# First expert layer of MoE1: w1 streamed per tile from DRAM and used as the stationary operand

## The diff under test

All w1 is no longer kept. SP reads the expert of each tile from `tile_e` and loads that expert's w1 (1 MB) from DRAM into one of two places (`w1t`) in the SP queue, the load for tile i + 2 when `hidden(i)` is done. In `hidden`, the operands change sides: 128x128 blocks of w1 are the stationary operand and `xT` (128 columns) is the moving one, so that 16 matmuls give the hidden layer already transposed. ACT's relu copy writes it straight to `hT`, which has two places now. The eight transposes, `hb`, and DVE's copies to `hT` are gone. The loops over tiles are unrolled by two for the two places, in PE, ACT and SP. The eight loads of w1 between the unit loads of stage 1 are gone.

```diff
-        w1s = region_b[:, 0:E * KD * F].rearrange("p (e k f) -> p e k f", e=E, k=KD)
+        w1t = region_b[:, 0:2 * KD * F].rearrange("p (u k f) -> p u k f", u=2, k=KD)
...
                     load_unit(b, q)
-                    if q % 3 == 0 and n_w1 < E:
-
-                        sp.dma_start(w1s[:, n_w1, :, :], A["moe_w1"][n_w1].rearrange("(k p) f -> p k f", p=P)
-                                     ).then_inc(s_w1, 16)
-                        n_w1 += 1
...
+            def load_w1(i, u):
+                e = sp.value_load(tile_e[0:1, bass.ds(i, 1)], min_val=0, max_val=E - 1)
+                sp.dma_start(w1t[:, u, :, :], A["moe_w1"][bass.ds(e, 1), :, :].rearrange("a (k p) f -> p (a k) f", p=P)
+                             ).then_inc(s_w1[u], 16)
...
+            sp.wait_ge(s_te, 1)
+            for i in range(2):
+                load_w1(i, i)
...
+            with sp.Fori(0, (NT - 3) // 2 - 1) as j:
+                for u in range(2):
+
+                    n_b = sp.snap(after(4 * j + 2 * u + 6))
+                    n_l = sp.snap(2 * j + u + 4)
+                    sp.wait_ge(s_b, n_b)
+                    load_w1(n_l, u)
+                    store_y(2 * j + u + 1)
...
-            def hidden(i):
-                e = pe.value_load(tile_e[0:1, bass.ds(i, 1)], min_val=0, max_val=E - 1)
+            def hidden(i, u, n, first=False):
+
+                pe.wait_ge(s_w1[u], 16 * (n + 1))
                 pe.wait_ge(s_xT, after(i + 1))
-                pe.wait_ge(s_hb, after(2 * i))
+                if not first:
+                    pe.wait_ge(s_hT, after(2 * i - 2))
                 for h in range(2):
-                    for k in range(KD):
-                        last = pe.matmul(ps[:, 1 + h, :], xT[:, k * P:(k + 1) * P],
-                                         w1s[:, bass.ds(e, 1), k, h * 512:(h + 1) * 512].rearrange("p a f -> p (a f)"),
-                                         start=(k == 0), stop=(k == 1))
+                    for f in range(4):
+                        for k in range(KD):
+                            last = pe.matmul(ps[:, 1 + 2 * u + h, f * P:(f + 1) * P],
+                                             w1t[:, u, k, (4 * h + f) * P:(4 * h + f + 1) * P],
+                                             xT[:, k * P:(k + 1) * P], start=(k == 0), stop=(k == 1))
                     last.then_inc(s_b, 1)
...
-            def hidden_transpose(i):
...
+            def tile_step(i, u, n):
+                hidden(i, u, n)
                 tile_transpose(i + 1)
                 result_transpose(i - 2)
-                result(i - 1, i - 2)
-                hidden_transpose(i)
+                result(i - 1, 1 - u, i - 2)
...
-                    act.wait_ge(s_ct, after(2 * i))
-                    act.activation(hb[:, h * 512:(h + 1) * 512], ps[:, 1 + h, :], ACT.Relu).then_inc(s_hb, 1)
+                    if h == 0 and not isinstance(i, int):
+                        act.wait_ge(s_dd, after(i - 1))
+                    act.activation(hT[:, u, h * 512:(h + 1) * 512], ps[:, 1 + 2 * u + h, :], ACT.Relu
+                                   ).then_inc(s_hT, 1)
...
-            def copy_hT(i):
-                for h in range(2):
-                    v.wait_ge(s_ct, after(2 * i + h + 1))
-                    v.wait_ge(s_dd, after(i))
-                    v.tensor_copy(hT[:, h * 512:(h + 1) * 512], ps[:, 3 + h, :]).then_inc(s_hT, 1)
```

More of the change, by code:

```diff
@@ L421, in build @@
         s_zst = sem("stage1_stored")
-        s_w1 = sem("w1_in")
+        s_w1 = [sem(f"w1_of_tile_in{u}") for u in range(2)]
+        s_te = sem("experts_of_tiles")
         s_zt = [sem(f"zt_in{q}") for q in range(10)]
@@ L740, in _, with store_y @@
             sp.dma_start(gates[1:1 + TP * GC, :].rearrange("(p c) a -> p (c a)", c=GC), gbuf[0:TP, :]).then_inc(s_gst, 16)
-            with sp.Fori(0, NT - 1) as i:
+            def load_w1(i, u):
+                e = sp.value_load(tile_e[0:1, bass.ds(i, 1)], min_val=0, max_val=E - 1)
+                sp.dma_start(w1t[:, u, :, :], A["moe_w1"][bass.ds(e, 1), :, :].rearrange("a (k p) f -> p (a k) f", p=P)
+                             ).then_inc(s_w1[u], 16)
+            def store_y(i):
                 row_y = sp.snap(i * P)
@@ L746, in _ @@
                 sp.dma_start(rows2[bass.ds(row_y, P), :], yr).then_inc(s_yst, 16)
-            sp.wait_ge(s_yr, after(2 * NT))
-            sp.dma_start(rows2[(NT - 1) * P:NT * P, :], yr).then_inc(s_yst, 16)
+            sp.wait_ge(s_te, 1)
+            for i in range(2):
+                load_w1(i, i)
+            for i in range(2):
+                n_b = sp.snap(after(2 * i + 2))
+                sp.wait_ge(s_b, n_b)
+                load_w1(i + 2, i)
+            store_y(0)
+            with sp.Fori(0, (NT - 3) // 2 - 1) as j:
+                for u in range(2):
+                    n_b = sp.snap(after(4 * j + 2 * u + 6))
+                    n_l = sp.snap(2 * j + u + 4)
+                    sp.wait_ge(s_b, n_b)
+                    load_w1(n_l, u)
+                    store_y(2 * j + u + 1)
+            sp.wait_ge(s_b, after(2 * (NT - 3) + 2))
+            load_w1(NT - 1, 0)
+            for i in range(NT - 4, NT):
+                sp.wait_ge(s_yr, after(2 * i + 2))
+                sp.dma_start(rows2[i * P:(i + 1) * P, :], yr).then_inc(s_yst, 16)
             sp.wait_ge(s_yst, after(16 * NT))
@@ L978, in tile_transpose, with result @@
                 last.then_inc(s_a, 1)
-            def hidden(i):
-                e = pe.value_load(tile_e[0:1, bass.ds(i, 1)], min_val=0, max_val=E - 1)
+            def hidden(i, u, n, first=False):
+                pe.wait_ge(s_w1[u], 16 * (n + 1))
                 pe.wait_ge(s_xT, after(i + 1))
-                pe.wait_ge(s_hb, after(2 * i))
+                if not first:
+                    pe.wait_ge(s_hT, after(2 * i - 2))
                 for h in range(2):
-                    for k in range(KD):
-                        last = pe.matmul(ps[:, 1 + h, :], xT[:, k * P:(k + 1) * P],
-                                         w1s[:, bass.ds(e, 1), k, h * 512:(h + 1) * 512].rearrange("p a f -> p (a f)"),
-                                         start=(k == 0), stop=(k == 1))
-                    last.then_inc(s_b, 1)
-            def hidden_transpose(i):
[L992 to L1000, removed]
+                    for f in range(4):
[3 more added lines that the diff above has]
+                                             xT[:, k * P:(k + 1) * P], start=(k == 0), stop=(k == 1))
+                    last.then_inc(s_b, 1)
+            def result(i, u, logits_of=None):
                 e = pe.value_load(tile_e[0:1, bass.ds(i, 1)], min_val=0, max_val=E - 1)
@@ L1005, in result @@
                 for k in range(KF):
-                    last = pe.matmul(ps[:, 5, 0:D], hT[:, k * P:(k + 1) * P],
+                    last = pe.matmul(ps[:, 5, 0:D], hT[:, u, k * P:(k + 1) * P],
                                      w2s[:, bass.ds(e, 1), k, :].rearrange("p a f -> p (a f)"),
@@ L1030, in _ @@
             tile_transpose(0)
-            pe.wait_ge(s_w1, 16 * E)
-            hidden(0)
+            hidden(0, 0, 0, first=True)
             tile_transpose(1)
-            hidden_transpose(0)
+            hidden(1, 1, 0, first=True)
+            tile_transpose(2)
             pe.wait_ge(s_w2, 16 * E)
[L1036 to L1041, removed]
+            result(0, 0)
+            def tile_step(i, u, n):
+                hidden(i, u, n)
                 tile_transpose(i + 1)
                 result_transpose(i - 2)
-                result(i - 1, i - 2)
-                hidden_transpose(i)
+                result(i - 1, 1 - u, i - 2)
+            with pe.Fori(0, (NT - 3) // 2) as j:
+                for u in range(2):
+                    tile_step(2 * j + u + 2, u, j + 1)
+            tile_step(NT - 1, 0, (NT - 1) // 2)
             result_transpose(NT - 2)
-            result(NT - 1, NT - 2)
+            result(NT - 1, 0, NT - 2)
             result_transpose(NT - 1)
@@ L1208, in copy_y @@
                 act.activation(yr[:, 0:D], ps[:, 5, 0:D], ACT.Copy, scale=tail[:, 0:1]).then_inc(s_yr, 1)
[L1210 to L1213, removed]
+            copy_hidden(0, 0)
+            copy_hidden(1, 1)
+            copy_y(0)
+            with act.Fori(0, (NT - 3) // 2) as j:
+                for u in range(2):
+                    copy_hidden(2 * j + u + 2, u)
+                    copy_y(2 * j + u + 1)
+            act.wait_ge(s_dd, after(NT - 2))
+            copy_hidden(NT - 1, 0)
+            copy_y(NT - 2)
             copy_y(NT - 1)
@@ L1380, in _ @@
             link(v.tensor_reduce(val[:, :], ct, AX.X, ALU.add))
[L1381 removed]
+            v.tensor_scalar(tile_e[:, :], val[:, :], float(E - 1), None, ALU.min).then_inc(s_te, 1)
+            v.wait_ge(s_te, 1)
             v.wait_ge(s_rst, 16 * NCK)
```

13 lines of the change are left out of this document (3 added, 10 removed).

## What the kernel has to compute

```python
# 1. spectral mixing: x [4, 2496, 256] -> rfft over the sequence -> complex 256x256 mix,
#    bias, soft threshold -> irfft; the result is read as 9984 rows of 256
# 2. MoE1: N, D, E, F = 9984, 256, 8, 1024
logits = x @ w_gate + modality_bias[modality_id]
e_idx = argmax(logits, axis=1)                  # one expert for each row
for e in range(E):
    h = maximum(x[e_idx == e] @ w1[e], 0)       # w1[e]: 256 x 1024
    out[e_idx == e] = gate_w * (h @ w2[e])      # w2[e]: 1024 x 256
# 3. MoE2: the same network with other weights, and an assignment in which
#    every expert takes exactly N/E = 1248 rows
```

## The kernel as it stood

| | |
|---|---|
| time, median of 3 runs | 2176.13 us (2165.04 to 2185.15) |
| the profiled execution's own time | given only as its span: 2225.9 us |
| mean granted TensorE clock in it | 0.896 of 2.4 GHz |
| TensorE busy | 1968.7 us of the span |
| MoE1's loop over tiles in it | from 571.7 to about 1290 us |

### Its profile

One profiled execution on the slowest core, in us unless ns is written; L12 is line 12 of the kernel. 1 busy time (PEld: TensorE's weight loads), 2 busy tenths in 40 slices (PEclk: granted clock), 3 DMA queues, 4 the chain that ended last, 5 costly groups with the idle time before them and its releaser, 6 DMA issues.

```text
span 2225.9 us, 33947 instructions
## 1 busy us (share of the span) xinstructions
PE 1968.7 (88%) x10486; PEld 1407.6 (63%) x10487; DVE 826.7 (37%) x2218; ACT 415.3 (19%) x897; POOL 408.4 (18%) x435
## 2 busy tenths in 40 slices
PE   4379999985999999999999943988998979898988
PEld 1179886762677777777777733574756655666656
DVE  1145551126322222222222256453545444545500
ACT  1112222220222121222222100212121212121221
POOL 0012220000222222222222201021213040404031
PEclk9789995555999999999999965999999989999999
DMA  7766434443111110101011101111111020202020
GB/s 168 230 203 194 125 74 133 133 136 115 29 31 31 31 31 29 34 29 33 30 31 31 29 10 34 29 50 35 45 39 61 23 82 2 68 16 84 0 84 24
DMA packets 65212, 144.35 MB, mean 65 GB/s; under 512 B 14298, under 2 KB 44752, under 8 KB 61605
## 3 DMA queue, kind: packets, MB, share of 16 engines
q1 hardware_dynamic: 42426, 84.52, 12.6%
q0 software_dynamic: 22752, 59.39, 9.0%
HBM read 90.69 MB, written 53.18 MB: 65 GB/s over the span
## 4 chain that ended last, share of the span: by engine, by line
PE 78%; DVE 8%; DMA 6%; issue 4%; another core or an unknown queue 1%; SPq 1%; ACT 1%; POOLq 0%; POOL 0%; DVEq 0%; ACTq 0%
PE ps L1006 14%; PE ps L1103 13%; PE ps L986 13%; PE ps L1115 8%; PE ps L887 4%; PE ps L995 3%; PE ps L922 3%; PE ps L1058 3%; DMA stage_out<-region_b 2%; PE ps L947 2%; DMA region_a<-in_x 2%; PE ps L1086 2%; PE ps L941 2%; PE ps L873 1%; PE ps L895 1%
## 5 line engine op out<-in xcount | busy, mean ns | idle before, releaser
L1103 PE MATMUL ps<-region_b 128*128 128x416 f32 x768 | 342.5, 571 | 11.0 <-issue 9.3
L1006 PE MATMUL ps<-region_a,region_c 128*128 x1360 | 345.3, 390 | 0.7 <-DVE region_c L1426 0.6
L986 PE MATMUL ps<-region_b,region_c 128*128 x680 | 308.8, 597 | 0.8 <-DVE region_c L1416 0.8
L1115 PE MATMUL ps<-region_b 128*128 128x256 f32 (+1 forms) x1280 | 294.0, 384 | 4.9 <-ACT region_b L1231 4.3
L1115 PEld LDWEIGHTS ps<-region_b 128*128 128x128 f32 (+1 forms) x1280 | 235.1, 188 | 43.6 <-ACT region_b L1231 8.9
L1006 PEld LDWEIGHTS ps<-region_a,region_c 128*128 128x128 f32 x1360 | 238.9, 191 | 23.1 <-issue 1.1
L796 POOL DMA_INDIRECT region_c<-rows_mixed,rows_of_tile_now x86 | 85.8, 998 | 744.2 <-DVE rows_of_tile_now L1420 530.0
L986 PEld LDWEIGHTS ps<-region_b,region_c 128*128 128x128 f32 x680 | 123.7, 192 | 124.9 <-issue 124.8
L1426 DVE COPY region_c<-ps 128x512 f32<-128x512 f32 x170 | 109.6, 686 | 241.2 <-PE ps L995 241.2
L1103 PEld LDWEIGHTS ps<-region_b 128*128 128x128 f32 x768 | 139.8, 203 | 85.4 <-issue 77.8
L1231 ACT ACTIVATE region_b<-ps 128x416 f32<-128x416 f32 x192 | 99.1, 517 | 341.6 <-PE ps L1103 297.5
(11 more groups left out here) (223 smaller groups left out, 2542.9 us busy)
## 6 DMA issues: line engine op xcount, KB each, us to landing
region_b<-in_moe_w POOLq DMA_DIRECT2D x16, 1024.0 KB, 6.2
rows_after_moe<-region_c SPq DMA_DIRECT2D x85, 130.0 KB, 1.9
region_a<-stage_out SPq DMA_DIRECT2D x80, 128.0 KB, 3.4
stage_out<-region_a POOLq DMA_DIRECT2D x80, 128.0 KB, 2.6
rows_mixed<-region_a SPq DMA_DIRECT2D x10, 950.6 KB
region_b<-in_moe_w SPq DMA_DIRECT2D x8, 1024.0 KB, 8.4
region_a<-in_moe_w SPq DMA_DIRECT2D x8, 1024.0 KB, 11.8
stage_out<-region_b SPq DMA_DIRECT2D x6, 960.0 KB
```

Source lines behind the costliest of these rows:

```text
L986: last = pe.matmul(ps[:, 1 + h, :], xT[:, k * P:(k + 1) * P], w1s[:, bass.ds(e, 1), k, h * 512:(h + 1) * 512].rearrange("p a f -> p (a f)" ...
L1006: last = pe.matmul(ps[:, 5, 0:D], hT[:, k * P:(k + 1) * P], w2s[:, bass.ds(e, 1), k, :].rearrange("p a f -> p (a f)"), start=(k == 0), sto ...
L1103: last = pe.matmul(ps[:, 2 + n % 2, 0:CH], w1b[:, kk, f * P:(f + 1) * P], xT2[:, kk, c * CH:(c + 1) * CH], start=(kk == 0), stop=(kk == KD ...
L1115: last = pe.matmul(ps[0:m, 4 + q % 2, 0:D], hT2[:, f, q * P:q * P + m], w2b[:, f, :], start=(f == 0), stop=(f == KF - 1))
```

## On the chip

New time over old: 0.969, so faster.

The changed kernel took **2107.69 us** in the median (2093.92 to 2120.91, 4 runs), the kernel before beside it 2175.89 (2165.04 to 2185.15, 4 runs): ratio 0.969, 95% interval 0.963 to 0.975. The forecast was 2109, with 2092 to 2150 as its range. The profiled execution of after took 2099.9 us for a span of 2097.9.

The account below looks back on a forecast made before the run. TensorE alone was taken to set the pace (78% of the span, all of MoE1's loop). 64 us from MoE1's steps plus 3 from stage 1 made 67: 2176 - 67 = 2109 us, range 2092 to 2150.

Parts of the forecast that it names:

- The first layer as 32 weight loads and passes: MoE1 step on TensorE: 4.31 us removed, 3.56 added, step 7.90 instead of 8.65; 64 us over 85 tiles.
- The rule that spoke against it: First layer on TensorE: by the skill page's ratio 1.45 it would take 5.1 us, the step growing by 0.8.
- weight loads show a little: Rival for the new first layer: matmuls at the slower rate of L887, time 2132 us; chance 0.15.
- don't hide at all: Rival for the new first layer: 32 exposed weight loads take 6.14 us, step 10.48, time 2329; chance 0.03.
- DVE and ACT: MoE1 step: DVE loses two 0.69 us copies, ACT's two stay; lost cover of transposes also costs nothing.
- The loads of w1 and the y store behind them: SP's queue in MoE1: w1 needed after 12.2 us, y store landed after 10.3; both fit, worth nothing.
- The gather: POOL's queue in MoE1: lands 5.16 us after the transposes, slack falls from 3.49 to 2.74 us, costs nothing.
- the rival: w1 load holds up MoE1's gather, deciding from 2.74 us of delay; time 2157, or 2268 at 4.6; chance 0.14.
- Stage 1: Batches 0 and 1 lose eight w1 loads from the queue; 3 us come back, between 0 and 4.
- Edges: Start and end of MoE1: first loads in early, transposes and copy waits missing; 0, between -2 and +2 us.
- The sum: Whole kernel: 64 + 3 = 67 us off the median, 2176 to 2109 us, ratio 0.969.

Follow-up runs that it names:

- Run 5: Changed kernel with each first-layer matmul cut into two of 64 columns, so 64 weight loads a step instead of 32: 2425.44 us, ratio 1.118.
- run 2: Changed kernel without the w1 loads in the loop, all tiles computing with the w1 of the first two: 2107.85 us, ratio 0.972.
- run 3: Kernel before with w1 streamed as in the change, but old operands, eight transposes and DVE's copies kept: 2165.04 us, ratio 0.999.
- run 6: Changed kernel with its one w1 load per step issued behind the y store, later in the step: 2106.67 us, ratio 0.972.
- run 4: Changed kernel with every w1 fetched twice, the second copy unread but waited for by the first layer: 2162.77 us, ratio 0.997.
- run 7: Changed kernel with every w1 fetched twice and TensorE's expert-number read moved to the start of the step: 2140.38 us, ratio 0.987.
- run 1: Kernel before with only stage 1's eight w1 loads moved behind the w2 loads, still resident, old first layer: 2165.97 us, ratio 0.998.

## Afterwards

### Why the prediction was right

**The first layer as 32 weight loads and passes.** Forecast 3.56 us, measured 3.57, from the row of L873. A run of 32 has the pace of a run of eight (0.112 against 0.111). The step was to be 7.90 and is 7.91; 64 us were forecast for 85 steps, and the windows have 59.6 for MoE1 with its edges, 60.5 for the 82 steady steps. The reason given was not quite the one that holds: the prediction had the loads hidden under the columns, at 3% more. Run 5 shows that the columns don't set the pace; by all that the rows show the loads do, and the columns hide under them. The two differ by these 3%. The number held because it was taken from a row of the same shape, which has the right pace whichever of the two sets it. For a matmul with fewer columns the prediction's reading would have failed, and the row of L873 couldn't have told, since there both are near 0.11.

**The rule that spoke against it.** 0.112 against the 0.1075 of the columns is a ratio of 1.04. The Trainium skill's page "TensorE: Matmul & The Clock Gate", section "Back-to-back issue gap", has 81 ns where the columns give 56, a ratio of 1.45; the layer here, float32 in two passes, doesn't show it. (From the old layer's 3.44 that ratio gives 4.99 us and not the 5.1 of the prediction; it changes nothing.) The rivals "weight loads show a little" and "don't hide at all" fall with that.

**DVE and ACT.** The two copies of DVE are gone (520 instructions in the window for 690), and the transposes' cover with them; nothing waits for `xT` or y in the steady steps. As forecast.

**The loads of w1 and the y store behind them.** Nothing was forecast, and nothing is what runs 2 and 3 show. The landing was taken too long (8.4 to 11.5; it is 4.9), on the safe side.

**The gather.** The estimate of its landing, 2.6 us after its start, was too short: 3.7, and 0.9 of that goes when the load is issued 2.1 us further ahead (run 6). In after it lands 2.56 + 3.7 = 6.26 us after the transposes of its step, so 1.65 of the 7.91 are left, not the 2.74 of the prediction. The point from which the rival decides lay nearer, too: the first thing that suffers isn't the row transposes but the register read behind their wait (run 4). The rival was real, at twice the traffic: runs 4 and 7. With the traffic of the change it wasn't met in the steady steps (for the start see Edges). The prediction's cover was there, though less of it than was written down.

**Stage 1.** 3 forecast; 3.3 in the stretch that was named, by run 1 and after alike. From the third vb copy on it is 4.2 in after and 3.05 in run 1 (40.60 us).

**Edges.** Forecast 0, within 2 us. From MoE1's first transposes to the first steady layer before has 18.2 us (553.55 to 571.74), after 19.4 (542.96 to 562.34); the tails are 16.3 and 16.06. In the start of after there is a wait for the third tile's gather:

```profile
555.83 0.44 PE L994 MATMUL ps<-ident,region_c 128*128 128x128 f32 x2 [1.15 <-DMA region_c<-rows_mixed,rows_of_tile_now]
556.93 5.40 PE L1017 MATMUL ps<-region_a,region_c 128*128 x16 [0.67 <-issue]
```

After these 1.15 us, and 0.67 more, the second layer ran at a granted clock of 0.68 and took 5.40 us where before has 3.72. Against that the very first layer took 5.37 us where before has 6.49, and the eight transposes behind it are gone; so the 1.2 us by which the start is longer are a sum of several terms. Run 2, without the loads, has neither the wait nor the slow second layer (3.71); run 6 has both again (1.10 and 5.40). This is the one place where the gather, held up by the loads, shows in the changed kernel, and by these rows it costs near to 2.8 us once.

**The sum.** 67 us were forecast and the medians differ by 68. The terms that the traces show add up to about 64 (60 in MoE1, 3 to 4 in stage 1), so that the time came out within 2 us of the forecast is in part luck; the mechanism and each term's size hold by themselves.

**What stays open.** How the gather's delay comes about. With one load issued 1.55 us ahead it takes 0.9 us more than with one 3.67 us ahead, with two 2.8 more; two stores in the saturated stage took 12.45. The runs without loads in MoE1 have no landing of this gather. By the medians it lands about when the loads ahead of it are through: in after at 1007.05, where the load lands at 1006.7; in the step of run 4 at 914.3, behind the first load (911.9) and just ahead of the second (914.9). The Trainium skill ("DMA: Bandwidth & Descriptors", "Queues, rings and completion order") has the engines alternate between queues packet by packet, by which one would expect a small gather hardly to notice a second load; run 4 speaks against that. But run 4 also fell short of the 2225 to 2270 us that a wait for the whole of both was expected to give. No run here separated the two, and the size of such a delay for another kernel has to be measured there.

### What to carry to other kernels

A product whose output is transposed next can be had in that form by exchanging the operands, if the moving operand is then still as long as a weight load: look for a group of the same shape on the chain, and see from a second width which of the two sets its pace. Streaming weights that used to be resident was free here in the steady steps, where they land before their layer, but it can take slack from other transfers; the ones to look at are the small ones that are issued just behind it. Here the gather took 0.9 us longer than in run 6, while the y store (2.0 us to landing, 1.9 before) and the gather of the router weights (2.7, 2.6 before) hardly changed. Count that slack to the first thing that is queued behind the late wait, a register read included, and not to the instruction that uses the data.

### What the runs showed of the hardware

A 128x128 float32 weight load with its pass takes 0.111 us in a stream at full clock, whether 64 or 128 columns follow it. A register read on TensorE's queue behind a late wait left the engine idle in run 4 (915.08 to 915.71 in the step shown; 47.8 us ahead of the second layer's weight loads in all 85 tiles); with the read ahead of the wait 1.5 us were left of that, though the loop got only 11 us shorter, since the next wait took most of its place. A small gather on POOL's queue landed 2.8 us after its issue when a load of 1 MB on SP's queue was issued 3.67 us ahead of it, 3.7 us when the load was issued 1.55 us ahead, and 5.6 us with two loads 1.55 and 1.08 us ahead.
